# VectorE makes the finished rows' low halves two items later in its order, and ScalarE issues their store

## The diff under test

In the first experts VectorE's function for finished rows is split. Its first part stays; the part that waits for ScalarE's high half and makes the low half (L1509 to L1513) becomes `rows_mixed_low`, called for item i - 2 in loop i, behind the low half of f = 1. The store of the finished rows leaves SyncE's order and enters ScalarE's, in loop i for item i - 2, behind the four ReLUs.

```diff
@@ sync_program
-        def x2_store(o):
-            v, nt = ITEMS[o]
-            e.wait_ge(s_x2, o + 1)
-            e.wait_ge(s_row2, o + 1)
-            e.dma_start(x2_dram.rearrange("(p i) w -> p i w", p=P)[:, v:v + nt, :],
-                        x2[o % 3][:, 0:nt, :]).then_inc(t_x2[o % 3], 16)
-
-        for i in range(NI + 4):
-            if i < NI:
-                xs_load(i)
-            if i >= 4:
-                x2_store(i - 4)
+        for i in range(NI):
+            xs_load(i)
             for piece in prep_of(i - 4):
                 split_store(*piece)
             for piece in prep_of(i - 2):
@@ scalar_program
+        def x2_store(o):
+            v, nt = ITEMS[o]
+            e.wait_ge(s_x2, o + 1)
+            e.wait_ge(s_row2, o + 1)
+            e.dma_start(x2_dram.rearrange("(p i) w -> p i w", p=P)[:, v:v + nt, :],
+                        x2[o % 3][:, 0:nt, :]).then_inc(t_x2[o % 3], 16)
+
         for i in range(NI + 1):
...
                     e.activation(h_pair(i, 0, f)[:, :, 0:n], bank[f].rearrange("p (c n) -> p c n", c=2)[:, :, 0:n],
                                  ACT.Relu).then_inc(s_hhigh, 1)
+            if i >= 2:
+                x2_store(i - 2)
             if i + 1 < NI:
                 rows_high(i + 1)
...
+        x2_store(NI - 1)
@@ vector_program
             e.tensor_scalar(x[:, 0:nt, C].bitcast(I32), ids[:, v:v + nt], -1.0, 0.0, ALU.add, ALU.max).then_inc(s_row2, 1)
+
+        def rows_mixed_low(o):
+            nt = ITEMS[o][1]
+            x, yc = x2[o % 3], ycol[o % 2]
             e.wait_ge(s_y2high, o + 1)
             for t in range(nt):
                 m = e.scalar_tensor_tensor(out=row_half(x[:, t], 1), in0=y_bank(o, t)[:, 0:C], scalar=yc[:, 2, t:t + 1],
...
                                                s_hlow, 1)
+                    if f == 1 and i >= 2:
+                        rows_mixed_low(i - 2)
             if i + 1 < NI:
                 rows_low(i + 1)
             if i + 2 < NI:
                 rows_scaled(i + 2)
+            if i == NI:
+                rows_mixed_low(i - 2)
             if i >= 1:
                 rows_mixed(i - 1)
...
+        rows_mixed_low(NI - 1)
```

## The program it belongs to

```python
def _moe_ref(x, w_gate, w_output_gate, w1, w2):      # x: 10112 x 256, 8 experts, F = 1024
    logits = x @ w_gate
    e_idx = np.argmax(logits, axis=1)
    ...
    for e in range(E):
        mask = e_idx == e
        h = np.maximum(x[mask] @ w1[e], 0.0)
        ye = h @ w2[e]
        out[mask] = gate_w[mask, None] * eom[mask, e, None] * ye

def _moe2_ref(x, w_gate, w1, w2):
    # greedy assignment of rows to experts with a capacity of N // E each
    ...
        out[mask] = np.maximum(x[mask] @ w1[e], 0.0) @ w2[e]
```

## Where the time went without the edit

| | before |
|---|---|
| median of 3 runs | 1536.9 us (1528.57 to 1537.59) |
| profiled execution | 1537.1 us, span 1535.0 us |
| TensorE matmul busy | 1282.0 us (84%) |
| VectorE busy | 1009.2 us (66%) |
| ScalarE busy | 522.6 us (34%) |
| TensorE idle before L868, ended by VectorE's L1488 | 65.8 us |
| granted TensorE clock, 640 to 700 us | 0.90 |

### Its profile

One profiled execution on the slowest core, in us unless ns is written; L12 is line 12 of the kernel. 1 busy time (PEld: TensorE's weight loads), 2 busy tenths in 40 slices (PEclk: granted clock), 3 DMA queues, 4 the chain that ended last, 5 costly groups with the idle time before them and its releaser, 6 DMA issues.

```text
span 1535.0 us, 29157 instructions
## 1 busy us (share of the span) xinstructions
PE 1282.0 (84%) x10275; PEld 1025.6 (67%) x10275; DVE 1009.2 (66%) x2758; ACT 522.6 (34%) x1146; POOL 307.2 (20%) x324
## 2 busy tenths in 40 slices
PE   7795897469898898889789952787999999989997
PEld 6673895248787687678668742555666676767676
DVE  5689437858676657667556568777867878774222
ACT  4435214313433434343333310222232323323443
POOL 5415225610000000000000000313141423323331
PEclk9896658779999898899999975788999999999999
DMA  8694726224445444444421101121212313122110
GB/s 290 213 384 162 293 103 240 97 77 132 145 159 172 158 153 152 158 150 155 138 98 41 38 15 55 42 73 45 73 52 73 109 33 101 35 93 93 48 49 24
DMA packets 59704, 181.18 MB, mean 118 GB/s; under 512 B 8656, under 2 KB 22864, under 8 KB 56496
## 3 DMA queue, kind: packets, MB, share of 16 engines
q1 hardware_dynamic: 48096, 148.08, 27.7%
q0 software_dynamic: 11472, 31.24, 6.3%
HBM read 128.38 MB, written 50.91 MB: 117 GB/s over the span
## 4 chain that ended last, share of the span: by engine, by line
PE 48%; DVE 21%; issue 4%; ACT 3%; DMA 3%; POOL 1%; SPq 0%; POOLq 0%; ACTq 0%; DVEq 0%
PE bank L949 12%; PE bank L868 11%; PE bank L888 10%; PE bank L931 8%; PE bank L963 3%; DVE arena L1241 2%; DMA w_halves<-arena 2%; DVE arena L1525 2%; DVE W L1769 2%; DVE arena L1744 2%; DVE arena L1567 2%; PE bank L973 1%; ACT arena L1130 1%; PE bank L855 1%; PE bank L916 1%
## 5 line engine op out<-in xcount | busy, mean ns | idle before, releaser
L868 PE MATMUL bank<-arena,W 128*128 128x256 f16 (+1 forms) x2256 | 262.3, 279 | 65.8 <-DVE arena L1488 65.8
L868 PEld LDWEIGHTS bank<-arena,W 128*128 x2256 | 217.7, 103 | 107.4 <-issue 71.4
L888 PE MATMUL bank<-W,arena 128*128 x2064 | 239.8, 276 | 0.0
L949 PE MATMUL bank<-W 128*128 128x256 f16 (+1 forms) x1920 | 236.3, 281 | 2.5 <-DVE W L1769 2.5
L931 PE MATMUL bank<-W 128*128 128x512 f16 (+1 forms) x1152 | 222.4, 346 | 1.7 <-DVE W L1769 1.2
L888 PEld LDWEIGHTS bank<-W,arena 128*128 128x128 f16 x2064 | 201.1, 98 | 30.6 <-issue 0.8
L949 PEld LDWEIGHTS bank<-W 128*128 128x128 f16 (+1 forms) x1920 | 189.4, 104 | 26.2 <-DVE W L1769 2.7
L1525 DVE SCALAR_TENSOR_TENSOR arena<-bank,arena 128x512 f16<-128x512 f32 (+1 forms) x188 | 116.2, 639 | 104.9 <-ACT arena L1103 104.8
L1769 DVE SCALAR_TENSOR_TENSOR W<-bank,W 128x512 f16<-128x512 f32 (+1 forms) x192 | 110.8, 593 | 112.4 <-ACT W L1164 111.9
L931 PEld LDWEIGHTS bank<-W 128*128 128x128 f16 x1152 | 108.1, 99 | 80.9 <-issue 4.8
L1956 POOL DMA_INDIRECT W<-rows_mixed,row_of x80 | 86.4, 1080 | 322.2 <-DVE row_of L1762 258.6
(11 more groups left out here) (279 smaller groups left out, 1598.9 us busy)
## 6 DMA issues: line engine op xcount, KB each, us to landing
arena<-w SPq DMA_DIRECT2D x64, 512.0 KB, 4.8
w_halves<-arena SPq DMA_DIRECT2D x32, 512.0 KB, 4.1
W<-w_halves SPq DMA_DIRECT2D x8, 2048.0 KB, 8.8
W<-w SPq DMA_DIRECT2D x6, 2048.0 KB, 12.2
arena<-rows_by_expert SPq DMA_DIRECT2D x39, 258.0 KB, 3.8
rows_mixed<-arena SPq DMA_DIRECT2D x39, 258.0 KB, 2.2
arena<-vT SPq DMA_DIRECT2D x9, 1024.0 KB, 6.6
W<-q SPq DMA_DIRECT2D x14, 640.0 KB, 4.5
```

Of the source, the lines that this page charges most:

```text
L868: m = e.matmul(bank[c // 2][:, (c % 2) * 2 * P:(c % 2) * 2 * P + n], expert_w(i, wl * KC * FF + k_ * FF + c * P, P), x16[:, (xl * KC + k_) ...
L888: m = e.matmul(y_bank(i, t)[:, 0:CE], h[:, a:a + P], expert_w(i, W2H + (2 * c + wl) * CE, CE), start=(c == 0 and wl == 0 and hl == 0), sto ...
L949: m = e.matmul(yb[0:rows, 0:C], h2[:, a:a + rows], wb[:, 2 * HW + (2 * c + wl) * C:2 * HW + (2 * c + wl + 1) * C], start=(c == 0 and hl == ...
```

## Measured

The kernel needs nearly the same time, 0.47% less.

| | before | after |
|---|---|---|
| median of 20 runs | 1533.21 us (1528.57 to 1538.79) | 1526.26 us (1520.7 to 1554.61) |
| profiled execution | 1537.1 us, span 1535.0 us | 1526.05 us, span 1524.0 us |
| TensorE matmul busy | 1282.0 us (84%) | 1270.6 us (83%) |
| VectorE busy | 1009.2 us (66%) | 1007.6 us (66%) |
| ScalarE busy | 522.6 us (34%) | 524.9 us (34%) |

The ratio of the times is 0.9953, with a 95% interval of 0.9935 to 0.9971: faster by 0.5%, or 7 us. The two longest runs of after, 1545 and 1555 us, lie over 1.5% above its shortest and are left out of the ratio. After the change L858 makes the hidden values (it was L868), L845 turns the rows (L855), L878 makes the outputs (L888), L1516 is the low half of the finished rows (L1511) and L1129 ScalarE's high half of a weight piece (L1130).

The account below looks back on a forecast made before the run. TensorE was taken as the limit on items without low pieces, about 11 us each. Per expert 9.8 - 5.6 - 1.7 = 2.5 us, 20 us over eight, gave 1517 us; predicted 1518 us, range 1496 to 1538 us.

Parts of the forecast that it names:

- what removes the wait: ScalarE's waits for half stores, 54.2 us in 15 places, all but vanish as SyncE sends the first some 9 us earlier.
- The way to a slower kernel that I named: Half stores still land late beside weight loads; new TensorE waits cost 58 us at worst; slower by over 1%: chance 0.10.
- what was given back, 9.8 us per expert, 78 us: TensorE ahead of and in the hidden matmuls: 7.3 us of gap plus 2.5 us of slower matmuls returned per expert.
- the new waits: Output matmuls wait for VectorE's moved work: 5.6 us per expert with low pieces, 1.7 us with maximum pieces.
- that TensorE keeps its clock over the shorter gaps: Condition on the hidden matmuls' gain: over shorter gaps TensorE keeps its clock, giving about 9.8 us per expert.

## Review

### Why the prediction was right about the waits and wrong about the clock

I forecast 1518 us, 19 us below the 1536.9 us known then, by a sum of 20 us; it became 7 us faster, 1533.21 to 1526.26 us. The time lies inside the range of 1496 to 1538 us, and within 1% of before, to which I gave a chance of 0.38; but the gain is well under half of the forecast.

**The main cause of the outcome.** The change is two changes with opposite signs. Moving the finished rows' store out from ahead of the half stores (SyncE's stores of the second experts' weight halves, for which ScalarE waits before it makes the next ones) is worth 75 us: with only the store moved the kernel took 1458.07 us against 1533.13 us. Making the finished rows' low halves between the second and third low half of the hidden values costs nearly all of it, 1526.26 - 1458.07 = 68 us, because the output matmuls wait for the single pair of banks that they write (the y banks) until VectorE has read them: TensorE idles 61.9 us in 34 places ahead of the outputs, and six groups of output matmuls behind such gaps run slow, 10.0 us more.

**Right: what removes the wait.** The forecast was that SyncE could send the half stores some 9 us earlier, so that ScalarE's wait for them all but vanishes. The 54.2 us of waits became none. Before, the first low half of a pair was made by 666.76 + 1.28 = 668.0 us, but its stores were issued only at 677.29, right behind the rows' store, which waited for VectorE's L1511:

```profile
666.76 1.28 DVE L1241 SCALAR_TENSOR_TENSOR arena<-arena,wscale 128x1024 f16<-128x1024 f32 x1
...
676.01 0.88 DVE L1511 SCALAR_TENSOR_TENSOR arena<-bank,arena 128x256 f16<-128x256 f32 x2 [0.76 <-ACT arena L1121]
...
676.91 0.33 SPq L730 DMA_DIRECT2D rows_mixed<-arena  x1
677.29 0.97 SPq L721 DMA_DIRECT2D w_halves<-arena  x2
```

After the change such a half is made by 665.15 + 1.28 = 666.4 us and its stores are issued at 667.98: 1.6 us instead of 9.3 us. The way to a slower kernel that I named, half stores that land late in any case, did not come. That it was the place in SyncE's order, and not the engine that issues, is shown by the kernel that only swapped the two stores on SyncE: 1456.74 us.

**Right: what was given back, 9.8 us per expert, 78 us.** The store's move alone gave 75 us. In the profile before, the eight long gaps are 54.7 us and the slow matmuls behind them 20.2 us, together 74.9 us.

**Right: the new waits.** In some items VectorE prepares a weight piece ahead of the moved low half: the low half of a weight (a low piece) or a maximum over weights (a maximum piece). I put the later start of the outputs at 3.0 us in an item with low pieces, which after the 0.4 us waited there already makes 5.6 us per expert, and at 0.85 us in an item with maximum pieces, 1.7 us per expert, 58 us in all. The steady item takes 11.07 us (hidden matmuls at 649.78 and 660.85 us before); in the profile after, output groups of items with low pieces start 682.07 - 667.95 = 14.12 us apart, 3.05 us more, and those of items with maximum pieces 706.03 - 694.05 = 11.98 us apart, 0.91 us more. The runs agree: of the 68 us that VectorE's new order costs, 10.0 are the slow groups, and 58 are left. With VectorE's first weight piece put behind the moved low half, the kernel took 1485.27 us, so it is this chain on VectorE that TensorE waits for. ScalarE, which after the change stood 55.7 us before its next work because it had to issue the rows' store, is not the cause of these waits: with VectorE's new order kept and the store back on SyncE that idle time was gone, the gaps of 2.87 and 0.73 us were the same, and the kernel took 1538.01 us, not less than the change.

**Wrong: that TensorE keeps its clock over the shorter gaps.** This was the condition under the 9.8 us, and the sum had no term for its failing. By the sum the idle time given back and the new waits, 58 us each, cancel, and the gain is the slow matmuls behind the long gaps, 8 x 2.5 = 20 us. The waits did cancel, 65.8 us before and 65.5 us after; but while the 20.2 us of slow matmuls behind the long gaps went, 10.0 us of new ones arose behind the new gaps. The profile before shows the granted clock at 0.50, the lower level of 1.2 GHz, for some 4 us behind the gap of 7.26 us. The profile after shows it at 0.50 again from 722.2 to 724.2 us, behind a gap of 2.87 us. Six of the seventeen output groups behind the longer new gaps (2.87 us and once 3.18 us) took 7.24 us instead of 5.57, 10.0 us in that execution. The stretch of the two-tile items became 505.99 - 496.36 = 9.6 us shorter; with those 10.0 us added back it is 19.6 us, against the 20 us of the sum. So the missing term is about half of the forecast gain, and most of the 12 us that it was too high by. Where the gaps were cut to 1.67 to 2.06 us (once 2.48), two groups were slow; with gaps of 0.4 us none was. The Trainium skill, "TensorE: Matmul & The Clock Gate", section "What's actually happening", has the array at 1.2 GHz when it has been idle and at 2.4 GHz once busy; the two levels in these rows agree.

**The rest of the difference.** The profiled execution before, 1537.1 us, was 3.9 us above the median of its 20 runs, that of after lies at its median. So the two profiles differ by 11 us and the medians by 7. I took the long gaps at 7.3 us each from one of them; the eight average 6.8 us, 4 us less in all. With what was measured in place of its terms the sum is 75 given back, less 58 for the new waits and 10 for the slow groups: 7 us.

### What to carry to other kernels

In these kernels each engine issued its transfers in a fixed order, and a transfer that waited held up those behind it. Where that is so, look which transfers another engine waits for, and put them ahead of those nobody waits for soon. That swap alone was worth 76 us here, without a second issuing engine and without touching VectorE. Before moving work to a later place on an engine, find what its last read frees: here it freed two banks that TensorE was about to write, so VectorE's work ahead of that read was paid on TensorE; one weight piece taken out from ahead of it brought 1526.26 us down to 1485.27 us.

### What the runs showed of the hardware

- Gaps of one length do and do not cost the clock. Of the sixteen gaps of 2.87 us in the profile after, five had slow matmuls behind them and eleven none; in the kernel with the store back on SyncE it was three of ten. Before the change a gap of 3.08 us had none, and each of the eight gaps of 6.2 to 7.3 us had; all six gaps of 3.5 to 4.5 us in the kernel with the store back on SyncE had too. With the weight piece behind the low half, one of seven gaps of 1.92 to 1.95 us had. What decides it for one gap was not found.
- The eighteen runs of after in the ratio spread from 1520.7 to 1536.3 us, those before from 1528.57 to 1538.79 us. The whole run's granted clock goes along, 0.912 in the shortest and 0.899 in the longest. If slow groups were all of the spread, it would be nine more of 1.67 us each (an estimate from those rows, not shown: only one execution has a trace).
- Starting behind a wait costs the outputs more than the gap shows: the steady item's outputs start 0.17 us before the last transposes end (655.45 against 655.02 + 0.60), and behind a gap of 0.73 us the item took 11.98 us, 0.91 us more than 11.07.
